# Second MLP: gate and value by Strassen's scheme on blocks of 768 tokens

### What is the reference?

```python
def _moe2_ref(x, w_gate, w_val, w_out, rms_g):   # x (2304, 512), w_gate and w_val (512, 1536), w_out (1536, 512)
    rms = np.sqrt(np.mean(x * x, axis=-1, keepdims=True) + 1e-06)
    xn = x / rms * rms_g
    g = xn @ w_gate
    silu = g * (1.0 / (1.0 + np.exp(-g)))
    val = xn @ w_val
    return (silu * val @ w_out).astype(np.float32)
```

### What does the change do?

The second MLP now goes over 3 blocks of 768 tokens and, in each, 6 pairs of 128-wide chunks. A pair's gate (and value) is a 256 x 768 result from a 512 x 256 weight and a 512 x 768 operand. Each is seen as 2 x 2 blocks and made by seven block products (Winograd's form of Strassen's scheme) in place of eight. Sums of weight blocks are made by POOL for every pair of every block, sums of token blocks by POOL once a block; hi and lo are taken of the sums. Weights are therefore loaded and split again for each pair, in two buffers. Some block products are copied out of PSUM by ACT (`snapshot`) while the sum in the bank goes on, and DVE adds them to others (`combine`). The output products of a pair follow the fifth block product of the next pair, six tiles of 128 tokens through two banks, and DVE adds each tile to a sum in SBUF (`y_sum`). The loops of the second MLP are written out in full.

Its core (the loads, splits and orders of the token sums and of the norm are cut; the removed functions are in the kernel above):

```diff
-    TB2 = 384
+    PIECE = KT * P
+    Q1 = 2 * C1
+    TH = 384
+    TB2 = 2 * TH
     NB2 = T // TB2
     C2 = F2 // P
-    LAG2 = 2
+    PB = C2 // 2
+    NP = NB2 * PB
     YT = TB2 // P
-    PIECE = KT * P
-    Q1, Q2 = 2 * C1, 3 * C2
+    WST = 14 * P
+    A11, A12, A21, A22, S2, S3, S4 = (2 * P * i for i in range(7))
+    S1 = A21
+    STEPS = (("X", A11, True), ("Z", A12, True), ("Y", S3, True), ("X", S2, False), ("X", S1, False),
+             ("X", S4, False), ("Y", A22, False))
+    NS = len(STEPS)
...
+        up_b = {"X": banks[4:6], "Z": banks[6:8], "Y": banks[0:2]}
+        y_b = banks[2:4]
+        ms_b = two_banks[3]
...
+            def load_pair(n):
+                c0 = 2 * (n % PB)
+                if n == 0:
+                    sp.wait_ge(s_h, C1 * (NB1 - 1) + 4 + BEGUN)
+                    sp.wait_ge(s_g_used, C1 * (NB1 - 1) + 3 + BEGUN)
+                elif n == 1:
+                    sp.wait_ge(s_g_used, C1 * NB1 + BEGUN)
+                else:
+                    sp.wait_ge(s_up, 2 * NS * (n - 1))
+                for m, src in enumerate((w_gate, w_val)):
+                    for c in range(2):
+                        sp.dma_start(wst_raw[n % 2][:, m, 1, PIECE * c:PIECE * (c + 1)]
+                                     .rearrange("p (t f) -> p t f", t=KT),
+                                     src.rearrange("(t p) f -> p t f", p=P)[:, :, (c0 + c) * P:(c0 + c + 1) * P]
+                                     ).then_inc(s_wst_in[n % 2][m], 16)
+            def load_out(n):
+                c0 = 2 * (n % PB)
+                if n == 0:
+                    sp.wait_ge(s_g_used, C1 * NB1 + BEGUN)
+                else:
+                    sp.wait_ge(s_y, YT * n)
+                for c in range(2):
+                    sp.dma_start(wo_raw[:, c, 1, :], w_out[(c0 + c) * P:(c0 + c + 1) * P, :]).then_inc(s_wo_in, 16)
...
+            def weight_sums(n):
+                for m in range(2):
+                    own = wst_raw[n % 2][:, m, 1, :]
+                    part = [own[:, at:at + 2 * P] for at in (A11, A12, A21, A22, S2, S3, S4)]
+                    a11, a12, a21, a22, s2, s3, s4 = part
+                    at = 3 * (2 * n + m)
+                    pool.wait_ge(s_wst_in[n % 2][m], 32 * (n // 2 + 1))
+                    pool.tensor_tensor(s3, a11, a21, ALU.subtract).then_inc(s_wst_part, 1)
+                    pool.wait_ge(s_wst_part, at + 1)
+                    pool.tensor_tensor(a21, a21, a22, ALU.add).then_inc(s_wst_part, 1)
+                    pool.wait_ge(s_wst_part, at + 2)
+                    pool.tensor_tensor(s2, a21, a11, ALU.subtract).then_inc(s_wst_part, 1)
+                    pool.wait_ge(s_wst_part, at + 3)
+                    pool.tensor_tensor(s4, a12, s2, ALU.subtract).then_inc(s_wst_sum, 1)
+            def weight_lo(n):
+                pool.wait_ge(s_wst_hi, 2 * n + 2)
+                pool.tensor_tensor(wst[n % 2][:, 1, 1, :], wst_raw[n % 2][:, 1, 1, :],
+                                   wst[n % 2][:, 1, 0, :].bitcast(f32), ALU.subtract).then_inc(s_wst_lo[1], 1)
...
+            def weight_hi(n, m):
+                act.wait_ge(s_wst_sum, 2 * n + m + 1)
+                act.activation(wst[n % 2][:, m, 0, :], wst_raw[n % 2][:, m, 1, :], ACT.Copy).then_inc(s_wst_hi, 1)
+            def out_hi(n):
+                act.wait_ge(s_wo_in, 32 * (n + 1))
+                act.activation(wo[:, :, 0, :], wo_raw[:, :, 1, :], ACT.Copy).then_inc(s_wo_hi, 1)
+            def snapshot(n, which, k, m):
+                act.wait_ge(s_up, up_done(n, k, m))
+                if n > 0:
+                    if m == 0:
+                        act.wait_ge(s_c, 6 * (n - 1) + (1, 3, 5)[which])
+                    else:
+                        act.wait_ge(s_g2, 4 * (n - 1) + (1, 2, 4)[which])
+                act.activation(snap[:, which, m, :], up_b["XYX"[which]][m][:, 0:TH], ACT.Copy).then_inc(s_snap, 1)
...
+            def pair_end(n):
+                silu_of(n, 2)
+                g_hi(n, 0)
+                out_hi(n)
+                g_hi(n, 1)
+            def pair(n):
+                i, p = n // PB, n % PB
+                later_block, more = p == PB - 1 and i + 1 < NB2, n + 1 < NP
+                if n > 0:
+                    pair_end(n - 1)
+                if p == 0 and i > 0:
+                    token_hi(i, 5)
+                    token_hi(i, 6)
+                if p == 1 and i + 1 < NB2:
+                    norm_hi(i + 1)
+                snapshot(n, 0, 0, 0)
+                snapshot(n, 0, 0, 1)
+                silu_of(n, 0)
+                if later_block:
+                    token_hi(i + 1, 0)
+                    token_hi(i + 1, 1)
+                snapshot(n, 1, 2, 0)
+                snapshot(n, 1, 2, 1)
+                if later_block:
+                    token_hi(i + 1, 2)
+                snapshot(n, 2, 3, 0)
+                snapshot(n, 2, 3, 1)
+                if later_block:
+                    token_hi(i + 1, 3)
+                if more:
+                    weight_hi(n + 1, 0)
+                    weight_hi(n + 1, 1)
+                if p == 0 and i + 1 < NB2:
+                    norm(i + 1)
+                if p == 1 and i + 1 < NB2:
+                    norm_root(i + 1)
+                silu_of(n, 3)
+                if later_block:
+                    token_hi(i + 1, 4)
+                silu_of(n, 1)
...
+            def weight_lo(n):
+                dve.wait_ge(s_wst_hi, 2 * n + 1)
+                dve.tensor_tensor(wst[n % 2][:, 0, 1, :], wst_raw[n % 2][:, 0, 1, :],
+                                  wst[n % 2][:, 0, 0, :].bitcast(f32), ALU.subtract).then_inc(s_wst_lo[0], 1)
...
+            def combine(n, which):
+                k, kind, c = ((1, "Z", 0), (4, "X", 3), (6, "Y", 2))[which]
+                for m in range(2):
+                    dve.wait_ge(s_up, up_done(n, k, m))
+                    dve.wait_ge(s_snap, 6 * n + 2 * which + m + 1)
+                    held = snap[:, which, m, :]
+                    if m == 0:
+                        if n > 0:
+                            dve.wait_ge(s_g2lo, 2 * n - 1 + c // 2)
+                        dst = g2f[:, c // 2, c % 2 * TH:(c % 2 + 1) * TH]
+                    else:
+                        dst = held
+                    dve.tensor_tensor(dst, held, up_b[kind][m][:, 0:TH], ALU.add).then_inc(s_c, 1)
+            def product(n, which):
+                at, c, other = ((0, 0, 0), (1, 3, 1), (2, 1, None), (3, 2, 2))[which]
+                own = g2f[:, c // 2, c % 2 * TH:(c % 2 + 1) * TH]
+                dve.wait_ge(s_silu, 4 * n + at + 1)
+                if other is None:
+                    dve.wait_ge(s_up, up_done(n, 5, 1))
+                    val = up_b["X"][1][:, 0:TH]
+                else:
+                    dve.wait_ge(s_c, 6 * n + 2 * other + 2)
+                    val = snap[:, other, 1, :]
+                dve.tensor_tensor(own, own, val, ALU.mult).then_inc(s_g2, 1)
...
+            def y_sum(n, t):
+                i, p = n // PB, n % PB
+                r = YT * n + t
+                dve.wait_ge(s_y, r + 1)
+                if p == 0:
+                    if i > 0:
+                        dve.wait_ge(s_y_out, 16 * (YT * (i - 1) + t + 1))
+                    else:
+                        dve.wait_ge(s_x2_out, 16 * NB1 + BEGUN)
+                    dve.tensor_copy(yacc[:, t, :], y_b[r % 2][:, :]).then_inc(s_yacc, 1)
+                else:
+                    dve.wait_ge(s_yacc, r - YT + 1)
+                    dve.tensor_tensor(yacc[:, t, :], yacc[:, t, :], y_b[r % 2][:, :], ALU.add).then_inc(s_yacc, 1)
+            def pair_end(n):
+                combine(n, 2)
+                product(n, 3)
+                g_lo(n, 0)
+                out_lo(n)
+                g_lo(n, 1)
+            def pair(n):
+                i, p = n // PB, n % PB
+                next_block, more = i + 1 < NB2, n + 1 < NP
+                later_block = p == PB - 1 and next_block
+                def y_sums(*tiles):
+                    if n > 0:
+                        for t in tiles:
+                            y_sum(n - 1, t)
+                if n > 0:
+                    pair_end(n - 1)
+                if p == 0 and i > 0:
+                    token_lo(i, 5)
+                    token_lo(i, 6)
+                if p == 1 and next_block:
+                    norm_lo(i + 1)
+                combine(n, 0)
+                product(n, 0)
+                if later_block:
+                    token_lo(i + 1, 0)
+                    token_lo(i + 1, 1)
+                if p in (2, 3) and next_block:
+                    norm_inverse(i + 1, p - 2)
+                if p == 4 and next_block:
+                    norm_scale(i + 1, 1)
+                if more:
+                    weight_lo(n + 1)
+                combine(n, 1)
+                y_sums(0, 1, 2)
+                if later_block:
+                    token_lo(i + 1, 2)
+                y_sums(3)
+                product(n, 1)
```

(183 more changed lines are left out.)

334 lines of the change are left out of this document (134 added, 200 removed).

### Where does the old version spend its time?

One profiled execution on the slowest core, in us unless ns is written; L12 is line 12 of the kernel. 1 busy time (PEld: TensorE's weight loads), 2 busy tenths in 40 slices (PEclk: granted clock), 3 DMA queues, 4 the chain that ended last, 5 costly groups with the idle time before them and its releaser, 6 DMA issues.

```text
span 1007.8 us, 19333 instructions
## 1 busy us (share of the span) xinstructions
PE 986.0 (98%) x7207; PEld 941.7 (93%) x7207; DVE 528.3 (52%) x961; ACT 407.0 (40%) x960; POOL 113.4 (11%) x122
## 2 busy tenths in 40 slices
PE   8899999999999999999999999999999999999998
PEld 7888999998999999999999999999999999999997
DVE  6887875765766758667456455234234234234211
ACT  6656544444444444444456344223223223223211
POOL 4665300002100012000011221000000000000000
PEclk9999999999999999999999999999999999999999
DMA  8931311013201032010154400100100100000000
GB/s 166 270 92 37 95 37 45 25 43 84 49 19 47 12 101 60 20 49 2 39 187 147 128 1 28 36 1 27 36 0 29 34 0 31 31 0 31 1 1 31
DMA packets 98801, 52.19 MB, mean 52 GB/s; under 512 B 60565, under 2 KB 92841, under 8 KB 98729
## 3 DMA queue, kind: packets, MB, share of 16 engines
q1 hardware_dynamic: 94584, 50.14, 17.8%
q10 hardware_dynamic: 4144, 1.03, 0.7%
HBM read 41.72 MB, written 9.44 MB: 51 GB/s over the span
## 4 chain that ended last, share of the span: by engine, by line
PE 88%; DVE 7%; issue 3%; ACT 2%; DVEq 0%; POOL 0%; POOLq 0%; ACTq 0%
PE banks L1266 30%; PE banks L1193 18%; PE banks L1179 17%; PE banks L1281 15%; PE banks L1160 2%; DVE pos L968 1%; PE banks L1144 1%; PE banks L1136 1%; PE banks L1122 1%; PE banks L1131 1%; PE banks L1165 1%; PE banks L1148 1%; ACT W_front L658 0%; PE banks L1229 0%; DVE g1lo L975 0%
## 5 line engine op out<-in xcount | busy, mean ns | idle before, releaser
L1266 PE MATMUL banks<-xnhi,W_front 128*128 128x384 f32 x672 | 176.0, 335 | 0.0
L1017 DVE TENSOR_TENSOR g<-banks,silu 128x384 f32<-128x384 f32 x72 | 40.1, 556 | 234.7 <-ACT silu L769 234.6
L1193 PE MATMUL banks<-g1hi,W_front 128*128 128x288 f32 x640 | 145.2, 303 | 0.0
L1179 PE MATMUL banks<-xhi,W_front 128*128 128x288 f32 x640 | 144.5, 303 | 0.0
L769 ACT ACTIVATE silu<-banks 128x384 f32<-128x384 f32 x72 | 35.4, 492 | 257.8 <-PE banks L1266 257.8
L1266 PEld LDWEIGHTS banks<-xnhi,W_front 128*128 128x128 f32 x672 | 121.9, 188 | 1.3
L968 DVE SCALAR_TENSOR_TENSOR pos<-neg,coef,pos 128x288 f32<-128x288 f32 x128 | 77.2, 603 | 80.3 <-ACT neg L726 80.2
L1266 PE MATMUL banks<-xnlo,W_front 128*128 128x384 f32 x336 | 112.4, 335 | 0.0
L1193 PEld LDWEIGHTS banks<-g1hi,W_front 128*128 128x128 f32 x640 | 107.2, 188 | 2.1
L1179 PEld LDWEIGHTS banks<-xhi,W_front 128*128 128x128 f32 x640 | 108.0, 190 | 0.7
L725 ACT ACTIVATE pos<-banks 128x288 f32<-128x288 f32 x128 | 52.2, 408 | 130.2 <-PE banks L1179 129.9
(11 more groups left out here) (156 smaller groups left out, 1903.7 us busy)
## 6 DMA issues: line engine op xcount, KB each, us to landing
W_raw<-in_moe_w_out_dram SPq DMA_DIRECT2D x26, 256.0 KB, 4.7
x_scratch<-xbuf SPq DMA_DIRECT2D x8, 576.0 KB, 3.6
xn<-x_scratch SPq DMA_DIRECT2D x6, 768.0 KB, 4.5
out_dram<-ysb SPq DMA_DIRECT2D x18, 256.0 KB, 2.1
vwin<-in_v_dram SPq DMA_DIRECT2D x90, 51.0 KB
W_raw<-in_moe_w_in_dram SPq DMA_DIRECT2D x16, 256.0 KB, 5.2
q_tok<-in_q_dram SPq DMA_DIRECT2D x56, 72.0 KB, 2.1
v<-in_v_dram SPq DMA_DIRECT2D x26, 144.0 KB
```

What stands on the lines that cost most here:

```text
L1017: dve.tensor_tensor(g2[:, c % 2, :], val_b[c % 2][:, 0:TB2], silu[:, c % 2, :], ALU.mult).then_inc(s_g2, 1)
L1179: last = pe.matmul(hb[c % 2][:, 0:TB1], w, x[:, t, :], start=(t + j == 0), stop=(t == KT - 1 and j == 2))
L1193: last = pe.matmul(acc[t][:, 0:TB1], w, g[:, c % 3, :], start=(c == 0 and j == 0), stop=(c == C1 - 1 and j == 2))
L1266: last = pe.matmul(bank[:, 0:TB2], w, x[:, t, :], start=(t + j == 0), stop=(t == KT - 1 and j == 2))
```

### What were the times without the change?

| | us |
|---|---|
| time, median of 3 runs (1010.08 to 1012.62) | 1011.8 |
| span of the profiled execution | 1007.8 |
| PE busy | 986.0 (98%) |
| DVE busy | 528.3 (52%) |
| ACT busy | 407.0 (40%) |
| POOL busy | 113.4 (11%) |

### Faster or slower?

The edit cost 2.7% of the run time.

The change made the kernel slower: 1038.8 us (median of 4 runs, 1034.71 to 1040.59) against 1011.5, a ratio of 1.0268, 95% interval 1.0245 to 1.0292. The profiled execution spans 1036.2 us.

A forecast was written before the change was run, and what follows sets the result against it. TensorE was taken to bound the second MLP: 1011.8 - 37.6 (fewer matmuls) + 29 (third output tile) + 2.5 (second pair) + 3 (block changes, end) = 1009 us by its rounding, 8 in 10 between 992 and 1026.

The forecast's parts named there:

- TensorE bounds, and 216 matmuls fewer are worth 37.6 us: Second MLP: gapless matmuls bound it; dropping 216 of 1728 gate and value matmuls at 0.174 us each saves 37.6 us.
- A chain of lo of the gate weights, additions and first output sum meets TensorE at the third output tile: Each of 16 pairs: DVE's chain ends after the third output tile wants its bank; TensorE stands 1.8 us, 29 us in all.
- Block changes and the end cost about 3 us: Second MLP, at changes of token block and at its end: about 3 us added.
- The hand-over costs nothing: Between first and second MLP: the prediction's sum had no term for it.
- The second pair waits some 2.5 us for its value weights: Second pair of the second MLP, without a burst ahead of it: waits some 2.5 us for value weights.
- The strongest way to the other side: Each pair: POOL's late weight sums block DVE longer, the wait becomes 2.8 us, time 1025 us; chance of slower 0.35.

### Why was the prediction wrong?

The main cause of the outcome is work that is done once for each token block, not once for each pair. Norm, sums and splits of 768 tokens, and the first weights, fall into the last block of the first MLP and into two block changes, where DVE, ACT and POOL have little room. The hand-over between the MLPs grew by 15.2 us and the two block changes cost 12, together as much as the kernel lost. Three more waits (19 us at the third output tiles, 11.5 for the second pair's weights, 7.5 at the end) used up nearly all of the 41 us that the missing matmuls save. (Hi is an operand's copy in fp32r and lo what that copy leaves; the hand-over runs from the store of the first MLP's seventh token block to the first gate matmul.) With norm, POOL's token sums and its lo cut to 16 columns at the hand-over alone, the kernel took 1022.9 us instead of 1038.8. With the token work of the later blocks cut alone it took 1024.4. With both cut, and the gate weights' lo moved behind the output sums, it took 988.7, against 1011.5 before the change. That kernel leaves out work that has to be done, so it shows where the time went and not that the change can be made faster.

Point by point:

- **TensorE bounds, and 216 matmuls fewer are worth 37.6 us.** Right, a little low. A pair that waits for nothing took 22.8 us against 25.1 for the same work before, which is 41 us over 18 pairs.
- **A chain of lo of the gate weights, additions and first output sum meets TensorE at the third output tile.** Right in mechanism: moving lo behind the sums removed that wait from every burst and 10.5 us from the kernel. Its size was too large: 29 us by the prediction, 19 by the trace. In an ordinary pair TensorE stood 0.92 us and the pair lost 1.2, not 1.8. The prediction took DVE's lo to be slowed by POOL's weight sums. Those took 0.73 to 0.93 us each and were over when DVE began lo (656.17 us, POOL done at 656.19), so lo took 2.02 us, its time alone. Of the 16 pairs seven had 2.02 or 2.03 us and the others 2.12 to 2.61, so blocking added at most 0.6 us.
- **Block changes and the end cost about 3 us.** Failed, and by most inside the second MLP; the prediction gave no reason for the figure. The block changes cost 12 us by the distances between third output tiles in the trace and 14.4 us when their work was cut. The end cost 7.5. Two tiles of the previous pair stand behind the last block product. DVE adds them up first (until 1017.97 us) and only then makes the last additions, product and lo of the hidden values (the first lo done at 1021.18), and the last output weights are loaded only from 1017.28 on and ready at 1022.79; matmuls go on at 1022.93. No run separated the two.
- **The hand-over costs nothing.** Failed, and it missed about as much as the step before. The prediction didn't count the hand-over at all and gave no reason; its sum begins where the second MLP begins. It cost 15.2 us (66.8 instead of 51.6 between the same two events). The weight splits that before did there are gone, but squares, scaling and lo of the weights stand between the operations that TensorE's next chunk hangs on: it waited 3.12 us behind the squares. POOL's operations of 1.8 to 4.2 us block DVE's there, and with POOL's token sums and its lo cut to 16 columns the hand-over took 60.9 us. The prediction used that blocking only for ordinary pairs, where it hardly acted.
- **The second pair waits some 2.5 us for its value weights.** Too small, and the wait was another. The third output tile behind it came 11.5 us late. The second weight buffer comes free with the end of the first MLP, and from there load, sums, hi and lo take until 585.7 us, 15.7 us behind the first matmul; DVE holds the additions that TensorE wants behind that lo. TensorE ran the next 14 us at a granted clock of 0.87. With load and sums of this pair left out, on top of the three edits, idle fell from 7.73 to 4.08 us, and the time only from 988.7 to 988.0 us, so load and sums hold at most half of this wait.
- **The strongest way to the other side, 1025 us by a 2.8 us wait in each pair.** Right in sign, but another mechanism: the loss per pair was less than half of that (1.2 us), the waits at the edges made the rest.

By these terms 1009 becomes: + 15 for the hand-over, + 9 for the second pair, + 17 for block changes and the end, - 10 for the third tile, - 4 for the pairs themselves: 1036, where 1038.8 was measured. The third tile was overrated by 10 us, which hid part of what was left out at the edges.

The blocking shows in the trace of the kernel after by the operands' places. The Trainium skill (SBUF — State Buffer, Who interferes with whom) says that a DVE instruction with two SBUF inputs contends with a GpSimd instruction that reads SBUF, and that one with at most one SBUF input, outside the two-port perf modes, doesn't. This trace agrees on both. Two operands in SBUF: 0.46 us became 3.68 beside POOL's 4.23 us. One operand in PSUM: the output sums took 0.69 us with POOL's 4.10 us operation running and with none. It also works the other way: a POOL sum of 0.74 us took 2.39 when DVE's lo of 2.40 us had begun before it.

### What carries over to other kernels?

Price a larger block at its edges first: count what each engine must do once for a block, find the stretch it falls into, and see which operations of the critical chain stand behind it in that engine's order. For DVE and POOL, look for operations that have both operands in SBUF at the same time, since in these traces the one that began later ended only after the other was done; keep POOL's long operations away from stretches in which DVE feeds TensorE. Where several places wait, a fix can push part of its wait to the next: with lo moved, the wait at the second block change grew from 2.41 to 4.53 us. Compare stage by stage: by stages the three savings in the second MLP added up to within 1 us of what the three edits gave together (31.5 and 32.5), while whole times left a gap of 9.

### What did the runs show of the hardware?

- POOL's subtraction of 1792 elements in each partition took 4.06 us where DVE's took 2.02 alone. The Trainium skill has an add of 2048 such elements at 1.96 times DVE's time (GPSIMD Engine Reference, 3.1 Elementwise — side-by-side cycle accounting); the trace agrees, with 2.0.
- A wait costs more than its length. Windows of after (us, busy us (x), granted clock before the DMA's two numbers) around the wait for the second pair's weights and at the end:

```profile
580.00:586.00 6.00, 0.66 (x4) 0.33 (x2) 2.65 (x2) 1.70 (x1) 5.63 (x6) 0.73 0.80 309
586.00:600.00 14.00, 12.35 (x60) 11.83 (x60) 9.15 (x10) 9.18 (x11) 12.04 (x6) 0.87 0.28 76
```
```profile
1017.00:1023.00 6.00, 0.31 (x3) 0.10 (x1) 5.04 (x8) 3.05 (x4) 0.00 (x0) 0.72 0.27 87
1023.00:1030.00 7.00, 7.00 (x24) 5.59 (x25) 2.72 (x4) 0.00 (x0) 0.00 (x0) 0.75 0.20 76
```

  Behind about 5.7 us of idle the granted clock, the mean of stretches at 1.2 and at 2.4 GHz, was 0.87 over the next 14 us and 0.75 over the next 7, while gaps of 0.92 us left it at 1.00 (770 to 820 us).
- The first 50 us, the same work in all eight profiled executions, had a granted clock between 0.86 and 1.00. The store of the first MLP's seventh token block came between 500.6 and 506.2 us, at 500.6 to 501.4 where that clock was 0.97 or 1.00 and at 505.4 to 506.2 where it was 0.86. Effects of a few us are therefore better read from stages than from whole times.
